# Order of the products of a two-part activation in a second matrix product

## The diff under test

In `product2` the nine matmuls of a step no longer go sum by sum. First all products of g_hi are made, with the high and the low weights of each sum, after a wait for g_hi alone (`g_hi_set`). Then comes the wait for g_lo (`g_ready`), and then the product of g_lo for each sum. `last_products`, which makes the last two steps, is as before.

```diff
--- before.py
+++ after.py
@@ -1629,23 +1629,26 @@
             part = part_of(t)
             if t in (0, TILES):
                 await_weights(part, False, ft)
-            pe.wait_ge(g_ready, n + 1)
+            pe.wait_ge(g_hi_set, n + 1)
             hi, lo = g_hi[gring(n)], g_lo[gring(n)]
             first, final = ft == 0, ft == FT - 1
+            by_token = t == 2 * TILES - 1
             for m, b in enumerate(sums(t)):
                 cols = slice(m * P, (m + 1) * P)
                 if first and taken_before(t, b):
                     pe.wait_ge(acc_taken[b], taken_before(t, b))
-                if t == 2 * TILES - 1:
-                    dst = acc[b][:, 0:DM]
-                    mm(dst, hi[:, cols], wo_hi[:, ft, :], start=first, stop=False)
-                    mm(dst, hi[:, cols], wo_lo[:, ft, :], start=False, stop=False)
-                    last = mm(dst, lo[:, cols], wo_hi[:, ft, :], start=False, stop=final)
+                for w in (wo_hi, wo_lo):
+                    if by_token:
+                        mm(acc[b][:, 0:DM], hi[:, cols], w[:, ft, :], start=first and w is wo_hi, stop=False)
+                    else:
+                        mm(acc[b][:, :], w[:, ft, cols], hi[:, :], start=first and w is wo_hi, stop=False)
+            pe.wait_ge(g_ready, n + 1)
+            for m, b in enumerate(sums(t)):
+                cols = slice(m * P, (m + 1) * P)
+                if by_token:
+                    last = mm(acc[b][:, 0:DM], lo[:, cols], wo_hi[:, ft, :], start=False, stop=final)
                 else:
-                    dst = acc[b][:, :]
-                    mm(dst, wo_hi[:, ft, cols], hi[:, :], start=first, stop=False)
-                    mm(dst, wo_hi[:, ft, cols], lo[:, :], start=False, stop=False)
-                    last = mm(dst, wo_lo[:, ft, cols], hi[:, :], start=False, stop=final)
+                    last = mm(acc[b][:, :], wo_hi[:, ft, cols], lo[:, :], start=False, stop=final)
             last.then_inc(g_used, 1)
 
         def last_products():
```

## What the kernel has to compute

```python
def _moe_ref(x, w_in, w_out):
    h = x @ w_in                                   # (3072, 384) @ (384, 2048)
    g = np.maximum(h, 0.0) + np.log1p(np.exp(-np.abs(h)))
    return (g @ w_out).astype(np.float32)          # (3072, 2048) @ (2048, 384)

def _moe2_ref(x, w_in, w_out):
    h = x @ w_in
    g = h * np.cos(h)
    return (g @ w_out).astype(np.float32)
```

## Baseline

| | |
|---|---|
| median of 3 runs | 1023.13 us (1022.34 to 1023.96) |
| profiled execution, its own time | 1021.11 us |
| its span | 1019.1 us |
| mean granted TensorE clock | 0.978 |
| TensorE matmuls, busy | 970.8 us (95%) |
| TensorE weight loads, busy | 801.1 us (79%) |
| VectorE, busy | 728.9 us (72%) |
| ScalarE, busy | 515.9 us (51%) |
| GpSimd, busy | 333.5 us (33%) |

### One profiled run, no edit

How to read it: one execution, slowest core, us unless ns; L and a number is a source line. 1 busy time by engine, 2 the same in 40 slices (tenths; PEclk the granted TensorE clock), 3 DMA queues, 4 the chain that set the end, 5 groups by cost and what they waited for, 6 DMA issues and landing times.

```text
span 1019.1 us, 24417 instructions
## 1 busy us (share of the span) xinstructions
PE 970.8 (95%) x10472; PEld 801.1 (79%) x10472; DVE 728.9 (72%) x1122; ACT 515.9 (51%) x848; POOL 333.5 (33%) x417
## 2 busy tenths in 40 slices
PE   4778899999999999999999999999999999999998
PEld 3676678778877778787788887888888888888897
DVE  4978775778587768755744676777868878688775
ACT  3564564563456355435644545545555455454543
POOL 2079458802950692088000596100100001001000
PEclk9769899999999999999999999999999999999999
DMA  9313123102110310011003421000101102010011
GB/s 206 65 33 96 32 49 64 48 5 43 37 48 17 57 39 17 18 34 48 13 5 95 158 90 62 1 1 9 54 1 30 34 2 61 1 26 7 1 32 31
DMA packets 110682, 42.55 MB, mean 42 GB/s; under 512 B 89040, under 2 KB 105936, under 8 KB 110576
## 3 DMA queue, kind: packets, MB, share of 16 engines
q1 hardware_dynamic: 105984, 39.73, 15.6%
q10 hardware_dynamic: 4592, 1.28, 0.6%
HBM read 31.56 MB, written 9.44 MB: 40 GB/s over the span
## 4 chain that ended last, share of the span: by engine, by line
PE 77%; DVE 11%; POOL 5%; ACT 4%; issue 2%; DMA 0%; SPq 0%; DVEq 0%; POOLq 0%
PE wide L1622 8%; PE wide L1624 7%; PE wide L1623 7%; PE wide L1646 6%; PE wide L1648 6%; PE wide L1647 6%; PE bank L1646 5%; PE bank L1648 4%; PE bank L1647 4%; PE bank L1624 4%; PE bank L1623 4%; PE bank L1622 4%; POOL inv L532 3%; POOL blk L529 2%; DVE g_lo L1199 2%
## 5 line engine op out<-in xcount | busy, mean ns | idle before, releaser
L1622 PE MATMUL wide<-x_hi,wi_hi 128*128 128x512 f32 x408 | 166.8, 409 | 0.9 <-DVE x_lo L983 0.9
L1199 DVE TENSOR_TENSOR g_lo<-tmp,g_hi 128x512 fp32r<-128x512 f32 x192 | 155.2, 808 | 6.6
L1623 PE MATMUL wide<-x_lo,wi_hi 128*128 128x512 f32 x408 | 159.8, 392 | 0.0
L1624 PE MATMUL wide<-x_hi,wi_lo 128*128 128x512 f32 x408 | 159.6, 391 | 0.0
L848 ACT ACTIVATE tmp<-wide 128x512 f32<-128x512 f32 x88 | 52.6, 598 | 196.2 <-PE wide L1624 195.9
L1190 DVE SCALAR_TENSOR_TENSOR tmp<-wide,tmp 128x512 f32<-128x512 f32 x88 | 60.6, 689 | 120.2 <-ACT tmp L852 119.9
L532 POOL TENSOR_TENSOR inv<-inv,blk 128x31 f32<-128x31 f32 (+15 forms) x155 | 119.4, 770 | 12.2
L1646 PE MATMUL wide<-g_hi,wo_hi 128*128 128x512 f32 x304 | 119.1, 392 | 0.0
L1648 PE MATMUL wide<-g_hi,wo_lo 128*128 128x512 f32 x304 | 119.0, 391 | 0.0
L1647 PE MATMUL wide<-g_lo,wo_hi 128*128 128x512 f32 x304 | 118.9, 391 | 0.0
L569 POOL TENSOR_TENSOR x_lo<-x_raw,x_hi 128x1536 fp32r<-128x1536 f32 x6 | 23.1, 3856 | 270.4 <-ACT x_hi L601 270.4
(11 more groups left out here) (181 smaller groups left out, 1869.4 us busy)
## 6 DMA issues: line engine op xcount, KB each, us to landing
stage<-in_moe_w_in SPq DMA_DIRECT2D x32, 192.0 KB, 3.1
stage<-in_moe_w_out SPq DMA_DIRECT2D x8, 768.0 KB, 4.9
qn<-in_q SPq DMA_DIRECT2D x24, 192.0 KB, 3.6
x_t<-x_res SPq DMA_DIRECT2D x6, 768.0 KB, 3.7
x_raw<-x_t SPq DMA_DIRECT2D x6, 768.0 KB, 4.9
res_v<-in_v SPq DMA_DIRECT2D x22, 192.0 KB, 3.7
out_x<-res SPq DMA_DIRECT2D x160, 24.0 KB, 1.5
kn<-in_k SPq DMA_DIRECT2D x32, 96.0 KB, 3.1
```

What stands on the lines that cost most here:

```text
L1199: nc.vector.tensor_tensor(lo, g, hi.bitcast(FP32), ALU.subtract).then_inc(g_ready, 1)
L1622: mm(dst, wi_hi[:, ft, kt, :], hi[:, kt, :], start=(kt == 0), stop=False)
L1623: mm(dst, wi_hi[:, ft, kt, :], lo[:, kt, :], start=False, stop=False)
L1624: last = mm(dst, wi_lo[:, ft, kt, :], hi[:, kt, :], start=False, stop=(kt == KT - 1))
```

## Forecast, written ahead of the run

TensorE was taken to bound the kernel. Twelve stalls (about 7 us) and two long ones (about 1.2 us each) made some 9 us at most; half kept gives 1023.1 - 4.5 = 1018.6 us, between 1014.8 and 1022.6.

## Timing with the edit

The kernel now needs 0.76% less time.

The changed kernel is faster. Its time was 1015.01 us (median of 4, 1014.14 to 1017.25) beside 1023.07 us (median of 4) of the kernel before; the ratio is 0.9924 with a 95% interval of 0.9906 to 0.9942. That is 8.1 us by the medians, and 5.9 to 9.6 us by the interval. Timed a second time on another occasion, it stood at 0.9936 (0.9919 to 0.9952). The profiled execution took 1014.14 us, its span is 1012.3 us, 6.8 us shorter than before.

The account below looks back on a forecast made before the run.

Parts of the forecast that it names:

- TensorE bounds; steps without a stall are worth nothing.: Where TensorE, 95% busy, never starves, reordering the matmuls and a wait already met are worth nothing.
- About 14 stalls, 13 us idle; twelve of them lose about 7 us.: Where the second product stands before g_lo: about 14 stalls, 13 us; twelve of 0.7 us lose nearly all, about 7 us.
- the list's 8.5 us: Idle time of the second product's weight load before g_lo in the waits list: 8.5 us in 12 stalls.
- The two long ones give 1.2 us each.: Two matmul stalls before g_lo, of 2.9 and 1.1 us, lose about 1.2 us each.
- I keep half, 4.5 us.: Half is kept, 4.5 us: some stalls lie where VectorE's chain or GpSimd's inverse sets the pace, some gaps are drain.
- The way to the other side: At eleven tiles' first blocks banks are asked for after four matmuls, not six: 0.5 us each, 1028 us; slower 0.06.

## Afterwards

### Why the prediction was right in its direction and short in its size

A step is one block of 128 inner features of one tile, 16 to a tile, counted from 0. The lead is how much earlier the changed kernel starts the same matmul than the kernel before, by their traces.

The main cause: six products on the high half, 0.23 us each, now run while VectorE still makes the low half, so that TensorE, which bounds the kernel, loses its stalls. With the new order but the old wait for the low half the kernel took 1021.5 us against 1022.0 us, no difference, and stalled in the same twelve steps. With two high products ahead of the wait instead of six it gained 4.6 us. With all six it gained 8.1 us, and 6.8 us when timed again. The change made in 17 of the steps alone gave 6.9 us. The 1015.0 us lie at the lower end of the range that was given (1014.8 to 1022.6 us), well below the 1018.6 us expected.

- **"TensorE bounds; steps without a stall are worth nothing."** Right. The change in all steps but the 14 that stalled took 1021.5 us against 1022.0 us. The second wait, for the low half, costs nothing that can be seen.
- **"About 14 stalls, 13 us idle; twelve of them lose about 7 us."** The idle time is too large by what it counts, the 7 us nearly right. The idle time of a weight load, which the waits list gives, is not lost time: the load is issued ahead of its matmul. By the starts of the matmuls the twelve short stalls were worth 5.3 us (0.82 us of idle before a load stood for 0.55 us), and with the slower restart behind each about 6.3 us were gained at them. So the 7 us that I let go there were near, though the list's 8.5 us and 13 us were not the size of anything.
- **"The two long ones give 1.2 us each."** Not borne out in the time. Both lie at steps 0 and 4, ahead of the end of the inverse that GpSimd computes. Step 0 alone gained 1.1 us, but in one trace TensorE then started step 4 2.1 us earlier and waited 1.97 us for the inverse. Over five traces with the change there, the lead at step 5 was between -1.5 and +0.9 us; without it, -0.1 and +0.2 us. TensorE's granted clock differed in this stretch: from 110 to 130 us it was 0.91 in the kernel before and in four traces with the change, 0.74 in the fifth, and 1.00 without the change. By an estimate (0.09 of 20 us) this could hide a gain of up to 1.8 us, so it is not shown that nothing was gained there.
- **"I keep half, 4.5 us."** This is the step that failed, and it had no row behind it. The twelve short stalls gave 6.3 us, and nearly all of it was kept: the lead grew by 6.0 us in one trace of the changed kernel and by 5.4 us in another between step 5 and the end. Of the two long ones nothing was kept that can be told from chance. In the first trace after, the lead shrank by 0.1 us or more between step 5 and the end only at step 69, by 0.65 us (in the second also at step 41, by 0.18 us). At step 69 TensorE came to a merge of the inverse before VectorE had its blocks. This is how that taking back looks in the kernel after; the same matmuls have no idle time ahead of them in the kernel before:

```profile
489.72 3.69 DVE L1072 STREAM_TRANSPOSE inv<-bank 32x256 f32<-32x256 f32 x8
...
493.55 1.16 PE L1324 MATMUL bank<-aT,inv 32*64 32x64 f32 x64 [0.58 <-DVE inv L1072]
```

- **What the prediction didn't see.** A removed stall brings TensorE up against the next g_lo. With the change only in the 14 steps that stalled before, two new stalls of 0.67 and 0.70 us appeared two steps after old ones, and the kernel gained 4.1 us; with the change in three more steps it gained 6.9 us. The full change covers these, so the error didn't show in its time, but a change placed by the list of stalls alone would have lost the 1.7 us that these two steps cost.
- **The way to the other side** (banks asked for two matmuls sooner at a tile's first block; eleven times 0.5 us, which makes 1028.6 us and not 1028) didn't happen: no wait of TensorE for ScalarE's copy of a sum is in the trace after, and the steps 16, 32, 48 and 64, which are such first blocks, gained 0.69, 0.69, 1.01 and 0.70 us.

That the place of a wait among the instructions decides at all is in line with the Trainium skill, "TensorE: Matmul & The Clock Gate", section "Step-by-step: what each phase is for": "The MATMULs themselves stay in program order". The traces agree: before the change, six products whose operands were all ready stood behind the wait for the low half, for 0.95 us at step 97, and nothing overtook it.

Left open: the traces account for 5.4 to 6.0 us, the timed medians for 6.8 and 8.1 us. The intervals (4.9 to 8.3 us and 5.9 to 9.6 us) hold the traces' sum or come within 0.5 us of it, and what is left is no larger than the differences between two traces at step 5. Nor is it settled why the gain at step 41, where the profile shows "issue" and no wait, was 0.4 us in one trace of the change and -0.2 us in the other. And in the first trace after, the low half was ready in time at four of the twelve steps (1.1 us of the gain), which the old order would have used as well; in the second trace the high products did cover it at three of these four, with the same gains.

### What to carry to other kernels

When an operand is made in two parts, one after the other, put all products of the part that is ready first ahead of the wait for the second; here it cost nothing where nothing stalled, and it covers a stall by as much as the products last (here six of 0.23 us). Size such a gain by the starts of the instructions on the engine that bounds, not by the idle time in the waits list, and ask of each stall what gates the engine next: where it was TensorE's own work here, the gain stayed; where it was the inverse, which runs on other engines as well, 0.65 us of it was taken back at step 69. Stalls can move when others go (two did here), so apply such a change everywhere rather than where the old trace stalls.

### What the runs showed that I had not expected

The two programs stay so exactly in step that the lead, once past step 97, was 6.85 us to within 0.01 us for the 368 us up to the last `product1`: a difference of two traces of the same work showed gains of 0.1 us, though the timed runs of the kernel before spread over 5 us (1019.9 to 1025.0). Much of that spread is there by step 0, about 85 us into the span: the lead of the seven later traces over that of the kernel before lay between -1.96 and +2.45 us there, with only one stall behind it, and by step 5, where VectorE had waited for the inverse on GpSimd, it was between -1.5 and +0.9 us.
